# Idle tiles behind the first expert's second product, table words read first, first gates inside the product, first tile in thirds, a shorter routing chain for the last batches

## The diff under test

The idle tiles are transposed behind the first expert's down instead of ahead of it, with the even ones in the two banks of pH instead of pY. ScalarE reads its eight table words ahead of the first expert's work instead of behind its first relu. The first expert's gate product stands after the second of four pairs of the up product instead of behind the last. The first tile is copied out of its bank in three pieces, each with its own signal, and the first three products wait for them one by one. For the last two batches the routing takes a chain (settle) in which the comparison that finds the expert reads the logits and the maximum, rather than the difference that is written to X. GpSimd makes the limits' tables ahead of the third batch's transfers instead of behind them, and waits once for each later batch instead of once for each tile.

```diff
@@ -145,6 +145,27 @@
         link(dve.tensor_tensor(first, first, self.active[:, 0:u], ALU.mult))
+        dve.tensor_tensor(self.hot[:, t:t + u, :], rid, bass.AP(first.tensor, first.offset, [*first.ap, [0, R]]),
+                          ALU.is_equal).then_inc(s["hot_done"], 1)
+    def settle(self, dve, s, b, lg, link):
+        ALU, AX = mybir.AluOpType, mybir.AxisListType
+        E, R = self.E, self.R
+        t, u = self.batches[b]
+        mx, eq, first, rid = self.mx[:, 0:u], self.eq[:, 0:u, 0:E], self.first[:, 0:u], self.rid[:, 0:u, :]
+        dve.wait_ge(s["route_const"], 3)
+        dve.tensor_scalar(self.active[:, 0:u], lg[:, :, E], 0.0, None, ALU.is_gt)
+        link(dve.tensor_reduce(mx, lg[:, :, 0:E], AX.X, ALU.max))
+        for k in range(u):
+            found = dve.scalar_tensor_tensor(eq[:, k, :], lg[:, k, 0:E], mx[:, k:k + 1], rid[:, k, 1:R], ALU.is_equal,
+                                             ALU.mult)
+        dve.tensor_tensor(self.X[:, t:t + u, self.DM:self.DM + E], lg[:, :, 0:E],
+                          bass.AP(mx.tensor, mx.offset, [*mx.ap, [0, E]]), ALU.subtract).then_inc(s["chosen"], 1)
+        link(found)
+        link(dve.tensor_reduce(first, eq, AX.X, ALU.min))
+        link(dve.tensor_tensor(first, first, self.active[:, 0:u], ALU.mult))
+        dve.wait_ge(s["chosen"], b + 1)
         dve.tensor_tensor(self.hot[:, t:t + u, :], rid, bass.AP(first.tensor, first.offset, [*first.ap, [0, R]]),
@@ -477,16 +498,18 @@
                     pool.wait_ge(s["blank_done"], 16 * routing.BLANKS)
+                if p == G - 1:
+                    pool.wait_ge(s["qf_done"], G)
+                    pool.wait_ge(s["kf_done"], G)
+                    pool.wait_ge(s["fend_out"], 16 * G)
+                    routing.limits(pool, s, thr, at)
                 if p in (3, 5, 7):
...
                     routing.run(pool, s, p // 2 - 1)
-            pool.wait_ge(s["qf_done"], G)
-            pool.wait_ge(s["kf_done"], G)
-            pool.wait_ge(s["fend_out"], 16 * G)
-            routing.limits(pool, s, thr, at)
             for b in range(G // 2 - 1, len(routing.batches)):
-                routing.scatter(pool, s, b, xs, tile_here)
+                pool.wait_ge(s["x_out"], tile_step(sum(routing.batches[b]) - 1) + 1)
+                routing.scatter(pool, s, b, xs)
@@ -913,14 +936,14 @@
-            def choose(b):
+            def logits(b):
                 t, u = routing.batches[b]
...
                 dve.wait_ge(s["lg_sum"], b + 1)
-                routing.choose(dve, s, b, lgs[:, 0:u, :], link)
+                return lgs[:, 0:u, :]
@@ -948,7 +971,7 @@
                 if c == 4 and p in (2, 4, 6):
-                    choose(p // 2 - 1)
+                    routing.choose(dve, s, p // 2 - 1, logits(p // 2 - 1), link)
                 if c == 5 and p in (2, 4, 6):
@@ -964,7 +987,7 @@
                 if c == 3 and p == G - 1:
-                    choose(3)
+                    routing.choose(dve, s, 3, logits(3), link)
                     routing.mark(dve, s, 3, link)
@@ -1013,8 +1036,7 @@
             for b in (4, 5):
-                choose(b)
-                routing.mark(dve, s, b, link)
+                routing.settle(dve, s, b, logits(b), link)
                 routing.run(dve, s, b)
@@ -1289,11 +1311,19 @@
+        def idle_bank(k, c):
+            return pX[:, c, 0:TILE] if k % 2 else pH[c // 2][:, c % 2 * TILE:(c % 2 + 1) * TILE]
         def idle_column(k):
...
             return eng.value_load(table[0:1, i], min_val=0, max_val=routing.PAD)
+        def turned_out(P, e):
+            return P.n(E + NK - 1, e + NK)
@@ -1425,7 +1455,7 @@
                 if e > 0:
-                    pe.wait_ge(P["xT_out"], P.n(E, e))
+                    pe.wait_ge(P["xT_out"], turned_out(P, e - 1))
                     pe.wait_ge(P["gB_out"], P.n(E, e))
@@ -1443,16 +1473,20 @@
                 unit_here(pe, P, 2 * e)
-                pe.wait_ge(P["xT_out"], P.n(E, e + 1))
+                pe.wait_ge(P["xT_out"], turned_out(P, e) - (NK - 1 if e == 0 else 0))
                 for i in range(NP):
...
                         for c in range(NK):
+                            if e == 0 and f == 0 and c > 0:
+                                pe.wait_ge(P["xT_out"], turned_out(P, 0) - (NK - 1 - c))
                             mm = pe.matmul(pH[i % 2][:, f % 2 * TILE:(f % 2 + 1) * TILE],
...
                     mm.then_inc(P["up_done"], 1)
+                    if e == 0 and i == 1:
+                        gate(P, 0)
@@ -1473,13 +1507,15 @@
                 pe.wait_ge(s[f"idle_in{k // 4}"], 64)
+                if k == 0:
+                    pe.wait_ge(last["h_out"], NP)
                 if k == 1:
-                    pe.wait_ge(last["xT_out"], 2)
+                    pe.wait_ge(last["xT_out"], turned_out(last, 1))
                 if k >= 2:
...
                     for i in range(2):
-                        mm = pe.transpose((pY, pX)[k % 2][:, c, i * SUB:(i + 1) * SUB],
+                        mm = pe.transpose(idle_bank(k, c)[:, i * SUB:(i + 1) * SUB],
                                           idle[:, k, i, c * 128:(c + 1) * 128], ident[0:SUB, 0:SUB])
@@ -1487,8 +1523,6 @@
                     up(P, e)
-                    if e == 0:
-                        gate(P, 0)
                     if isinstance(P.r, int) and e == 1:
@@ -1496,11 +1530,11 @@
                         turn(P, IDLE)
+                    down(P, e)
                     if isinstance(P.r, int) and e == 0:
...
                         idle_free(FIRST_IDLE - 2)
-                    down(P, e)
@@ -1538,19 +1572,19 @@
                     act.wait_ge(P["idle_act"], k)
-                act.activation(kept[:, 0:2, bass.ds(at, TILE)], (pY, pX)[k % 2][:, 0:2, 0:TILE], ACT.Copy)\
-                    .then_inc(P["idle_act"], 1)
+                two = pX[:, 0:2, 0:TILE] if k % 2 else pH[0][:, 0:2 * TILE].rearrange("p (c t) -> p c t", c=2)
+                act.activation(kept[:, 0:2, bass.ds(at, TILE)], two, ACT.Copy).then_inc(P["idle_act"], 1)
...
                     if e == 0:
+                        if isinstance(P.r, int):
+                            ats = [column(act, idle_column(k)) for k in range(FIRST_IDLE)]
                         soft(P, 0)
...
                             soft(P, e + 1)
-                        if isinstance(P.r, int) and e == 0 and i == 0:
-                            ats = [column(act, idle_column(k)) for k in range(FIRST_IDLE)]
                     if isinstance(P.r, int) and e == 0:
@@ -1586,7 +1620,11 @@
                     dve.wait_ge(P["kept"], P.n(NK * E, NK * (e - 1)))
-                dve.tensor_copy(xT[:, e % 2], pX[:, 0:NK, 0:TILE]).then_inc(P["xT_out"], 1)
+                if e == 0:
+                    for c in range(NK):
+                        dve.tensor_copy(xT[:, 0, c, :], pX[:, c, 0:TILE]).then_inc(P["xT_out"], 1)
+                else:
+                    dve.tensor_copy(xT[:, e % 2], pX[:, 0:NK, 0:TILE]).then_inc(P["xT_out"], 1)
@@ -1604,7 +1642,7 @@
                     dve.wait_ge(s["idle_dve"], k)
-                dve.tensor_copy(kept[:, 2, bass.ds(at, TILE)], (pY, pX)[k % 2][:, 2, 0:TILE]).then_inc(s["idle_dve"], 1)
+                dve.tensor_copy(kept[:, 2, bass.ds(at, TILE)], idle_bank(k, 2)).then_inc(s["idle_dve"], 1)
```

## The program it belongs to

```python
for t in range(S):                                   # 4 x 8 heads, S=768, D=48
    S_re, S_im = (a_re_n*S_re - a_im_n*S_im + kv, a_re_n*S_im + a_im_n*S_re)
    y[:, :, t] = np.einsum('bhd,bhde->bhe', q[:, :, t], S_re)
...
do_compute = x @ w_skip > 0                          # x: 3072 x 384
out = x.copy()
xc = x[do_compute]
logits = xc @ w_gate                                 # 8 experts
e_idx = np.argmax(logits, axis=1)
probs = softmax(logits)                              # gate_w = probs at e_idx
h = np.maximum(xc[mask] @ w1[e], 0.0)                # 384 -> 1024
y[mask] = gate_w[mask, None] * (h @ w2[e])           # 1024 -> 384
out[do_compute] = xc + y
...
h = x @ w_in                                         # 384 -> 2048
return (h * sigmoid(h)) @ w_out                      # 2048 -> 384
```

## Baseline

| | before |
|---|---|
| median of 3 runs | 858.09 us (857.64 to 858.4) |
| profiled execution, its own time | 857.83 us |
| its span | 856.1 us, 13210 instructions |
| granted TensorE clock, mean | 0.998 |
| TensorE busy (matmul) | 834.7 us (98%) |
| VectorE busy | 361.0 us (42%) |
| ScalarE busy | 343.4 us (40%) |
| GpSimd busy | 158.6 us (19%) |
| products with w1, 384 of 224 columns | 74.3 us busy, 353 ns of one, 1.8 us idle before |
| products with w2, 384 of 224 columns | 74.1 us busy, 353 ns of one, 0.0 us idle before |

### One profiled run, no edit

The page is one execution under the profiler, slowest core; times in us unless marked ns, Lnnn a source line. Parts: engine busy times, 40 slices in busy tenths (PEclk is TensorE's granted clock), DMA queues, the critical chain, the costliest instruction groups (busy, mean ns, idle before and its releaser), DMA issues.

```text
span 856.1 us, 13210 instructions
## 1 busy us (share of the span) xinstructions
PE 834.7 (98%) x5190; PEld 745.4 (87%) x5190; DVE 361.0 (42%) x674; ACT 343.4 (40%) x636; POOL 158.6 (19%) x196
## 2 busy tenths in 40 slices
PE   8899999999998799999999999999999999999997
PEld 6578888888897699999998998999999999999997
DVE  1588888889686223333222122132132132132112
ACT  6888988898643121111113222222222222222221
POOL 3101222622405025455100001001001001001001
PEclk9999999999999999999999999999999999999999
DMA  9999698576533778988610001001001001000001
GB/s 170 156 189 265 87 140 123 109 107 85 133 139 128 189 191 253 213 228 245 219 8 1 1 0 38 1 1 38 1 1 37 1 1 38 1 1 37 1 1 39
DMA packets 174998, 77.33 MB, mean 90 GB/s; under 512 B 152424, under 2 KB 168136, under 8 KB 174928
## 3 DMA queue, kind: packets, MB, share of 16 engines
q1 hardware_dynamic: 170000, 60.55, 35.1%
q0 software_dynamic: 4928, 15.84, 6.6%
HBM read 60.81 MB, written 15.59 MB: 89 GB/s over the span
## 4 chain that ended last, share of the span: by engine, by line
PE 88%; DMA 3%; ACT 3%; issue 3%; DVE 1%; POOL 1%; SPq 1%; POOLq 0%; DVEq 0%; ACTq 0%
PE f_pU L1753 23%; PE f_pO L1759 23%; PE e_pY L1466 9%; PE e_pH L1452 7%; PE sc L549 5%; PE kvp L563 4%; PE yp L581 3%; PE yp L583 2%; PE sc L599 2%; PE tq L531 2%; PE tk L536 2%; PE cs L506 2%; DMA idle<-xs 2%; PE cs L519 1%; PE cs L520 1%
## 5 line engine op out<-in xcount | busy, mean ns | idle before, releaser
L1753 PE MATMUL f_pU<-f_xT,wi 128*128 128x512 f32 x864 | 215.1, 395 | 0.8 <-DVE f_xT L1694 0.8
L1759 PE MATMUL f_pO<-wo,gT 128*128 128x384 f32 x1152 | 213.8, 336 | 0.0
L1759 PEld LDWEIGHTS f_pO<-wo,gT 128*128 128x128 f32 x1152 | 202.6, 188 | 7.5
L1753 PEld LDWEIGHTS f_pU<-f_xT,wi 128*128 128x128 f32 x864 | 161.3, 188 | 32.5 <-DVE f_xT L1694 1.2
L1710 DVE TENSOR_TENSOR gT<-g,gT 128x512 fp32r<-128x512 f32 x96 | 66.5, 692 | 286.5 <-ACT gT L1737 286.5
L1732 ACT ACTIVATE g<-f_pU 128x512 f32<-128x512 f32 x96 | 57.5, 599 | 298.3 <-PE f_pU L1753 298.3
L1700 POOL DMA_INDIRECT out<-o,row_of x24 | 24.1, 1004 | 419.1 <-DVE o L1721 412.7
L1452 PE MATMUL e_pH<-e_xT,ring 128*128 128x224 f32 x384 | 74.3, 353 | 1.8 <-DVE e_xT L1589 1.0
L1452 PEld LDWEIGHTS e_pH<-e_xT,ring 128*128 128x128 f32 x384 | 72.5, 190 | 2.3 <-issue 1.2
L1466 PE MATMUL e_pY<-hT,ring 128*128 128x224 f32 x384 | 74.1, 353 | 0.0
L1466 PEld LDWEIGHTS e_pY<-hT,ring 128*128 128x128 f32 x384 | 72.1, 190 | 0.2 <-ACT store L1541 0.2
(11 more groups left out here) (180 smaller groups left out, 981.4 us busy)
## 6 DMA issues: line engine op xcount, KB each, us to landing
ring<-in_moe_w SPq DMA_DIRECT2D x16, 1536.0 KB, 10.2
ring<-in_a_re SPq DMA_DIRECT2D x8, 576.0 KB, 8.6
ring<-in_a_im SPq DMA_DIRECT2D x8, 576.0 KB, 8.7
ring<-in_q SPq DMA_DIRECT2D x8, 576.0 KB, 7.8
ring<-in_k SPq DMA_DIRECT2D x8, 576.0 KB, 8.5
vraw<-in_v SPq DMA_DIRECT2D x8, 576.0 KB, 6.5
xs<-zero SPq DMA_DIRECT2D x9, 343.9 KB, 8.9
part<-in_moe_w_in POOLq DMA_DIRECT2D x12, 256.0 KB, 6.6
```

Source lines behind the costliest of these rows:

```text
L1753: mm = pe.matmul(pU[f % 2][:, :], wi[:, pw, c, f * 128:(f + 1) * 128], xT[b % 2][:, px, c, :], start=(k == 1), stop=(k == NK * len(TERMS)))
L1759: mm = pe.matmul(pO[t][:, 0:DM], gT[f % GB][:, pg, t * 128:(t + 1) * 128], wo[:, pw, f, :], start=(f == 0 and k == 0), stop=(f == NF - 1 a ...
```

## Expected

Bound by one serial stretch, TensorE running almost without a gap from the first tile, so its pauses count in full; 0.4 + 0.76 + 1.0 + 0.4 + 0.2 + 0.4 = 3.2 us off 858.1 gives 854.9 us, range 853.9 to 856.0.

## On the chip

The kernel needs nearly the same time, 0.28% less.

| | before | changed |
|---|---|---|
| median, 19 runs of each side by side | 858.71 us (857.5 to 860.51) | 855.89 us (855.07 to 858.95) |
| ratio of the times | | 0.9972 (0.9964 to 0.998) |
| profiled execution, its own time | 857.83 us | 855.66 us |
| its span | 856.1 us | 853.9 us |
| granted clock, mean | 0.998 | 0.996 |

The change makes the kernel faster by 0.28%, 2.4 us by the ratio, where 3.2 us were forecast. The median lies inside the range that was given, at its upper end; the gain is three quarters of the one that was summed up.

The account below looks back on a forecast made before the run.

Parts of the forecast that it names:

- first tile copied in thirds: TensorE idles 1.04 us behind the first turn, mostly the 0.86 us copy; a third should release the first product: 0.4 us.
- table words first: Before ScalarE's second relu, TensorE stands 0.76 us; reading the words while ScalarE has nothing else to do removes all of it.
- gate inside the product: TensorE waits 1.02 us for VectorE to spread the gate; made halfway through, it is spread before the turn asks: 1.0 us.
- small gaps: Small issue gaps of TensorE beside each removed wait: 0.4 us added to the sum.
- idle tiles behind w2's product: Behind the second product, the 0.25 us wait for the idle tiles' transfers goes; with restarts perhaps 0.4 us.
- the routing term: Last transfer of routed rows: a shorter chain and fewer waits give 0.1 to 0.4 us, say 0.2 us.
- nothing later should give it back: After the removed pauses: the weights' transfers have slack and what follows just starts earlier, so the 3.2 us stays.

## Review

### Why the prediction was right in kind and off in size

The direction was right, and so was the mechanism of the gain. TensorE's work from the first tile to the end stands in one row, and what it no longer waits for is gained. From the turn of the first tile to the feed-forward's first product the kernel before took 163.42 us, and the changed one 160.51 or 160.52 us in each of its three profiles in which the clock was full there: 2.9 us less. Term by term, from the traces of the two kernels:

| term | forecast | measured in the traces |
|---|---|---|
| first tile copied in thirds (turn to first product, 1.84 to 1.37 us) | 0.4 us | 0.47 us |
| table words first, gate inside the product, small gaps (first product to idle tiles before, to w2's product after, 12.85 to 10.63 us) | 0.76 + 1.0 + 0.4 us | 2.22 us |
| idle tiles behind w2's product (both together, 15.54 to 15.21 us) | 0.4 us | 0.33 us |
| routing and landing of the first tile (first turn, 285.21 to 285.37 us) | 0.2 us | -0.16 us |
| sum | 3.2 us | 2.86 us, of which 2.75 us reach the feed-forward and the last transfer issued |
| by the ratio of 19 runs each | 3.2 us | 2.4 us |

Two steps failed. The one that the two traces pin down is the routing term: it was expected that a shorter chain and fewer waits would let the first tile land 0.1 to 0.4 us earlier, 0.2 us in the sum. It landed 0.16 us later. The other terms together gave what was forecast (3.02 against 2.96 us), so this term makes up the 0.34 us by which the sum of the traces falls short. What bound the last transfer of rows was GpSimd's own pace: it issues one every 1.28 us, with 0.30 us idle between two, with a wait per tile and without one. The prediction's own row bounded the term: the last transfer stood 0.39 us behind the one before it and any other 0.30 us, so a shorter chain could win 0.09 us. Counted from the last transfer of the third batch, it starts 10.28 us later with the old routing, 10.23 to 10.26 us later with the new one at full clock, and 10.32 us later in the changed kernel's profile, where the half clock slowed the rank products in the chain. With the old routing put back alone, the changed kernel took 854.8 us, not more.

The other is the step "nothing later should give it back", which weighed transfers and what follows, but not TensorE's clock. TensorE has pauses between 272 and 277 us and then, behind some fillers (products whose result nobody reads), waits for the first tile. In 18 of the 20 profiles the granted clock falls to half for 3 to 7 us somewhere between 275 and 293 us; the two without such a dip had nine fillers in place of five. Where the dip falls on the fillers ahead of 285 us it costs nothing; where it falls on the first expert, the kernel is late. Of four single profiled runs of the changed kernel, the one with its dip ahead of 285 us took 855.16 us, and those with the dip on the first expert took 857.15, 858.19 and 858.43 us, with 6.5 to 7.3 us for the first product's 24 records instead of 4.8 us. In 13 of 30 timed runs the changed kernel was in the late group; in the 19 of the comparison it was 8, and with two more the median would have been 856.85 us or above, outside the range. That it lies inside is in part luck.

Such a dip costs the changed kernel more than the old one: 2.8 against 2.0 us, counted from the first turn, in one profile each with an extra filler that pushes the dip to 285 or 286 us. The old kernel stood idle in that stretch for ScalarE's table words and for the idle tiles' transfers, and half-speed products filled those pauses (the relu's from 0.76 to 0.20 us, the transfers' from 0.25 us to nothing). This can explain why 2.75 us in the traces were 2.4 us in the runs. An estimate, with the dip on the first expert in 4 of 10 runs of both kernels: 2.75 - 0.4 x (2.8 - 2.0) = 2.4 us. It is not shown. The share in the old kernel is not known, since its runs do not part as clearly; the first tile landed 0.3 us later on average in 16 profiles with the new routing than in three of the old kernel, which would explain nearly as much; and the interval of the runs, 1.7 to 3.1 us, holds both figures. How the last 0.35 us divide stays open.

The Trainium skill describes such a fall on its page "TensorE: Matmul & The Clock Gate": in the section "HAM oscillation — how this bites in real kernels" a wait of TensorE for a transfer lets the clock fall to half, so that the next products run slowly. The traces here agree, after a shorter wait than the page's example has: with the idle tiles put back ahead of the second product, TensorE waited 2.28 us for their transfers, and the clock was granted at 0.57 over 303 to 307 us. In the section "What's actually happening" the moment at which the clock rises to full varies from run to run of one kernel. Here the fall varies too: the dip of the unaltered changed kernel began at 277, 278 or 285 us.

The main cause of the gain is thus that three pauses of TensorE are shorter or gone (0.47 us for the first tile's copy, and 2.22 us for the table words and the gate), and it is held by the idle tiles' new place. That part was priced at 0.4 us as a term of its own, and the price is right as a difference of the two traces (0.33 us); but it is also what lets the others count. With the idle tiles back in their old place alone the kernel took 858.26 us (ratio 0.9997, 0.9986 to 1.0008): TensorE waited 2.28 us instead of 0.25 us for transfers that land near 303 us, and the clock fell behind that wait. The terms don't add: each pause that is removed ahead of a fixed event in time moves into the wait for that event, unless other work is put in front of it.

### What to carry to other kernels

When several pauses are taken out of one serial stretch, look for the next event in it that doesn't depend on that stretch (a landing transfer, another engine's long register reads) and put independent work ahead of it; undo each part alone to see which of them only makes room for the others. Work that needs only an eviction between two pieces is better spread between products than run as a block: the eight idle tiles, one behind every three products, made the kernel 853.5 us, 0.5% under the kernel before (ratios 0.9945 and 0.9954). In the traces 1.4 us of that come from the spreading, on top of the change. And when TensorE has to wait for a transfer right ahead of a dense stretch, profile the same kernel several times before pricing the change: pauses in that stretch can hide a part of a fall of the clock, and a kernel without them pays it in full.

### What the runs showed of the hardware

- The dip of TensorE's clock can be moved. One filler product more in an idle stretch near 276 us kept the clock full there, and it fell at 285 us instead, in the first expert: all 11 runs were late (856.44 us at the least). So one filler more can be worse than one fewer, when the fillers end before the awaited tile lands. With nine in place of five fillers behind it as well, the clock was full in most runs, but not in all (6 of 27 runs, over three kernels, were late).
- ScalarE took 4.0 us to read eight table words into registers behind its first relu (no row of it between 290.2 and 294.3 us in the kernel before), 0.5 us a word as an estimate.
- The last transfer's end, from its issue to the end of the span, varied from 3.0 to 3.8 us between executions, more than some parts of this change are worth.
